# Two feed-forward layers on one core: the widening products taken two token blocks at a time, with seven products in place of eight

**Profile.** How to read it: one execution, slowest core, us unless ns; L and a number is a source line. 1 busy time by engine, 2 the same in 40 slices (tenths; PEclk the granted TensorE clock), 3 DMA queues, 4 the chain that set the end, 5 groups by cost and what they waited for, 6 DMA issues and landing times.

```text
span 2408.7 us, 29627 instructions
## 1 busy us (share of the span) xinstructions
PE 2359.9 (98%) x10470; PEld 1944.3 (81%) x10470; DVE 1446.2 (60%) x2225; ACT 544.8 (23%) x876; POOL 291.0 (12%) x146
## 2 busy tenths in 40 slices
PE   6889999999999999999999999999999999999999
PEld 4668888888888888888878888888888888888887
DVE  8776565565665655656665565565565565555654
ACT  4521121221211212212132222121121221221221
POOL 5632112022021120220410000000000000000000
PEclk8999999999999999999999999999999999999999
DMA  5510000000000000000100000000000000000000
GB/s 191 163 43 27 18 26 26 9 26 26 17 26 17 26 26 9 26 26 17 35 31 9 12 14 9 9 17 9 9 17 9 9 17 9 9 10 16 0 9 9
DMA packets 34273, 60.74 MB, mean 25 GB/s; under 512 B 3009, under 2 KB 22209, under 8 KB 34241
## 3 DMA queue, kind: packets, MB, share of 16 engines
q1 hardware_dynamic: 34240, 60.32, 7.8%
HBM read 47.99 MB, written 12.32 MB: 25 GB/s over the span
## 4 chain that ended last, share of the span: by engine, by line
PE 93%; DVE 5%; issue 1%; ACT 0%; DMA 0%; DVEq 0%; SPq 0%; ACTq 0%
PE ring L240 53%; PE X L240 23%; PE O L604 16%; DVE g_parts L956 1%; DVE g_parts L954 1%; DVE qk_parts L870 1%; DVE work L943 1%; DVE qk_parts L857 1%; PE O L240 0%; DMA qk_raw<-k 0%; PE O L494 0%; ACT work L774 0%; DVE norm L889 0%; DVE s_acc L905 0%; ACT qk_sq L710 0%
## 5 line engine op out<-in xcount | busy, mean ns | idle before, releaser
L240 PE MATMUL ring<-x_parts,gv_parts 128*128 128x502 f32 x3456 | 836.9, 392 | 0.8 <-ACT x_parts L780 0.8
L774 ACT ACTIVATE work<-ring 128x502 f32<-128x502 f32 x672 | 397.2, 591 | 1683.4 <-PE ring L240 1605.0
L240 PEld LDWEIGHTS ring<-x_parts,gv_parts 128*128 128x128 f32 x3456 | 650.7, 189 | 138.6 <-issue 1.2
L240 PE MATMUL X<-g_parts,wout_parts 128*128 128x502 f32 x2304 | 578.5, 391 | 9.4 <-DVE g_parts L956 9.4
L240 PE MATMUL ring<-v_parts,weff 128*128 128x502 f32 x2304 | 586.3, 392 | 0.8 <-issue 0.6
L240 PEld LDWEIGHTS X<-g_parts,wout_parts 128*128 128x128 f32 x2304 | 434.9, 189 | 102.2 <-DVE g_parts L956 12.0
L240 PEld LDWEIGHTS ring<-v_parts,weff 128*128 128x128 f32 x2304 | 434.8, 189 | 94.1 <-DVE work L943 3.5
L940 DVE TENSOR_TENSOR work<-work,ring 128x502 f32<-128x502 f32 x288 | 195.1, 677 | 510.6 <-PE ring L240 510.3
L604 PE MATMUL O<-p_parts,w2out_parts 128*128 128x502 f32 x1728 | 441.2, 389 | 0.6 <-DVE p_parts L954 0.6
L943 DVE TENSOR_TENSOR work<-ring,work 128x502 f32<-128x502 f32 x384 | 260.8, 679 | 268.6 <-ACT work L774 268.5
L604 PEld LDWEIGHTS O<-p_parts,w2out_parts 128*128 128x128 f32 x1728 | 324.5, 188 | 74.0 <-DVE p_parts L956 4.8
(11 more groups left out here) (75 smaller groups left out, 515.0 us busy)
## 6 DMA issues: line engine op xcount, KB each, us to landing
v_raw<-v_t SPq DMA_DIRECT2D x24, 502.0 KB, 3.6
out_t<-out_sb SPq DMA_DIRECT2D x44, 251.0 KB, 2.2
qk_raw<-q SPq DMA_DIRECT2D x24, 256.0 KB, 2.8
qk_raw<-k SPq DMA_DIRECT2D x24, 256.0 KB, 3.0
qk_raw<-q SPq DMA_DIRECT2D x15, 384.0 KB, 3.3
qk_raw<-k SPq DMA_DIRECT2D x15, 384.0 KB, 3.8
w_raw<-w_out SPq DMA_DIRECT2D x7, 512.0 KB, 3.9
w_raw<-w_in SPq DMA_DIRECT2D x4, 512.0 KB, 7.5
```

Of the source, the lines that this page charges most:

```text
L240: ins = nc.tensor.matmul(out, w[c][a], x[c][b], start=first and n == 0, stop=last and n == len(terms) - 1, skip_group_check=True)
L774: nc.scalar.activation(work[:, slot(kind, n, last), :], bank(kind, n, last), ACT.Sigmoid if kind == "p" else ACT.Tanh).then_inc(act_done, 1)
```

**Old kernel.**

- median of 3 runs: 2410.79 us (2410.14 to 2412.17)
- span of the profiled execution, first to last instruction: 2408.7 us
- difference of that span to the lowest and highest run: 1.4 to 3.5 us
- PE busy, share of the span, matmuls: 2359.9 us, 98%, 10470
- DVE busy: 1446.2 us, 60%
- ACT busy: 544.8 us, 23%
- POOL busy: 291.0 us, 12%
- mean granted TensorE clock: 0.994

**Task.**

```python
def _attn_ref(q, k, v, tau):            # B, N, C = 2, 6016, 256
    qn = q / (np.linalg.norm(q, axis=1, keepdims=True) + 1e-06)
    kn = k / (np.linalg.norm(k, axis=1, keepdims=True) + 1e-06)
    s = kn.transpose(0, 2, 1) @ qn / tau          # 256 x 256, over the channels
    a = softmax(s)                                 # with 1e-9 added to the sum
    return v @ a
def _moe_ref(x, w_in, w_out):           # 12032 tokens, 256 -> 2048 -> 256
    h = x @ w_in
    return (h - np.tanh(h)) @ w_out
def _moe2_ref(x, w_gate, w_val, w_out): # 12032 tokens, 256 -> 1536 -> 256
    return (sigmoid(x @ w_gate) * (x @ w_val)) @ w_out
reference = _moe2_ref(_moe_ref(_attn_ref(q, k, v, tau)))
```

**Patch.** Both widening products of a layer are taken for a pair of token blocks at a time, as the product of a 2 by 2 matrix of weight tiles and a 2 by 2 matrix of activation tiles (two chunks of the contraction by two blocks of tokens). A "quad" is such a product: its four results are two feature tiles by two blocks. Seven tile products (`m1` to `m7`) replace eight. They work on seven combinations of the weight tiles (`w7`, made by ACT and by POOL's `combine7` and `lo7`) and seven of the activations (`xp`, made by `x_hi`, `x_lo` and `sum1` to `sum4`). Four intermediate sums are made in PSUM: ACT copies `m1` into a second bank (`seed`) and `m5` to SBUF (`keep_m5`), DVE adds them (`u4`, `c22`), and later matmuls add to these banks.

A phase A (hidden layer) has 8 quads for each pair of blocks, a phase B (gated layer) 12. The order is now: batch 0, phase A for its 6 pairs; phase B for its 6 pairs; then batch 1 likewise. Between the phases the hidden layer's result goes out to DRAM (`x2_kept`) and comes back. The first wide weights of a phase are made while the phase before is ending (`units_at`). The HI copies move from DVE to ACT. The wide products have three PSUM banks in place of four, a fourth is for the attention; each block of the pair has two banks for its narrow products. Pieces of `weff` are 256 columns wide. Nothing is looped any more: all 240 quads are written out.

The diff, cut to its core:

```diff
...
+        def banks(s):
+            return (ring[:, 0 if s % 2 == 0 else 2, 0:N], ring[:, 1, 0:N], ring[:, 2 if s % 2 == 0 else 0, 0:N])
...
+            def load_raw(g):
...
+                for t in range(2):
+                    n = b * PER_BATCH + 2 * i + t
+                    if ph == "A":
+                        sp.dma_start(raw[:, t, :, :], v_v[:, :, bass.ds(token0(n), N)]).then_inc(raw_loaded, 16)
+                    else:
+                        sp.wait_ge(stored[t], 16 * (2 * PAIRS * b + i + 1))
+                        sp.dma_start(raw[:, t, :, :], x2_kept[:, n, :, :]).then_inc(raw_loaded, 16)
+            def store(g, t):
...
+                sp.wait_ge(evacuated[t], g + 1)
+                if ph == "A":
+                    sp.dma_start(x2_kept[:, n, :, :], out_sb[:, t, :, :]).then_inc(stored[t], 16)
...
+                if Q.q == 0 and Q.g > 0:
+                    store(Q.g - 1, 0)
+                    if Q.ph == "A":
+                        store(Q.g - 1, 1)
+                if Q.q == 1 and Q.g > 0 and Q.ph == "B":
+                    store(Q.g - 1, 1)
+                if Q.q == 1 and Q.g + 1 < ALL_PAIRS:
+                    load_raw(Q.g + 1)
...
+            def combine7(b, ph, n):
...
+                if ph == "A":
+                    pool.wait_ge(piece_evac, evacs7(u))
+                else:
+                    pool.wait_ge(w7_loaded[u % 2], loads7(u))
+                pool.tensor_tensor(r[:, 4, :], r[:, 0, :], r[:, 1, :], ALU.subtract).then_inc(t_made, 1)
+                pool.tensor_tensor(r[:, 5, :], r[:, 2, :], r[:, 0, :], ALU.subtract).then_inc(t_made, 1)
+                pool.wait_ge(t_made, 4 * u - 2)
+                pool.tensor_tensor(r[:, 6, :], r[:, 5, :], r[:, 1, :], ALU.add).then_inc(t_made, 1)
+                pool.wait_ge(t_made, 4 * u - 1)
+                pool.tensor_tensor(r[:, 7, :], r[:, 3, :], r[:, 6, :], ALU.subtract).then_inc(t_made, 1)
+            def lo7(b, ph, n):
+                u = unit(b, ph, n)
...
+                w = w7[:, place7(ph, n)]
+                for a, z in ((0, 2), (2, 4), (4, 6), (6, 7)):
+                    pool.tensor_tensor(w[:, LO, a:z, :], w7_raw[:, u % 2, 1 + a:1 + z, :],
+                                       w[:, HI, a:z, :].bitcast(F32), ALU.subtract).then_inc(w7_lo_done, 1)
...
+            for Q in quads:
+                for n in units_at(Q):
+                    combine7(*n)
+                    lo7(*n)
...
+            def wide(Q, part, c, out, first):
+                if Q.q == 0:
+                    pe.wait_ge(x_lo_done, 7 * Q.g + c + 1)
+                w = w7[:, place7(Q.ph, Q.q), :, part, :]
+                x = xp[:, place_x(Q.g, c), :, :]
+                return products(out, [(w[:, HI], w[:, LO])], [(x[:, HI], x[:, LO])], first, True)
+            def m1(Q):
+                if Q.i == 0:
+                    wait_unit(pe, unit(Q.b, Q.ph, Q.q))
+                if Q.s > 0:
+                    if quads[Q.s - 1].ph == "A":
+                        pe.wait_ge(tile11_made, hidden_before(Q.s))
...
+            def m5(Q):
+                if Q.s > 0:
+                    pe.wait_ge(tile12_made, Q.s)
+                wide(Q, 3, 2, banks(Q.s)[1], True).then_inc(m5_done, 1)
+            def m6(Q):
+                pe.wait_ge(seeded, Q.s + 1)
+                wide(Q, 5, 3, banks(Q.s)[0], False).then_inc(m6_done, 1)
+            def m2(Q):
+                wide(Q, 2, 1, banks(Q.s)[2], False).then_inc(c11_done, 1)
+            def m7(Q):
+                pe.wait_ge(u4_made, Q.s + 1)
+                wide(Q, 4, 4, banks(Q.s)[0], False).then_inc(m7_done, 1)
+            def m3(Q):
+                wide(Q, 1, 5, banks(Q.s)[1], False).then_inc(c12_done, 1)
+            def m4(Q):
+                pe.wait_ge(c22_made, Q.s + 1)
+                wide(Q, 6, 6, banks(Q.s)[0], False).then_inc(c21_done, 1)
...
+            def down22(Q):
+                pe.wait_ge(lo22_done, Q.s + 1)
+                narrow(Q, 1, 2 * Q.q, 2, BOTH, Q.q == 0, False).then_inc(down22_done, 1)
...
-            ffn_block(0, 0, first=True)
-            with nc.Fori(1, PER_BATCH - 1, engines=[ENG.PE], hint_back_edge=True) as i:
-                ffn_block(i, 0)
-            ffn_block(PER_BATCH - 1, 0, finish=True)
-            with nc.Fori(PER_BATCH, BLOCKS - 1, engines=[ENG.PE], hint_back_edge=True) as i:
-                ffn_block(i, 1)
-            ffn_block(BLOCKS - 1, 1, last=True)
...
+            for Q in quads:
+                before = quads[Q.s - 1] if Q.s > 0 else None
+                after = quads[Q.s + 1] if Q.s + 1 < TOTAL else None
+                m6(Q)
+                m2(Q)
+                if before is not None:
+                    if before.ph == "A":
+                        down22(before)
+                    else:
+                        out1(before)
+                m7(Q)
+                m3(Q)
+                if Q.ph == "A":
+                    if before is not None:
+                        if before.ph == "A":
+                            down21(before, BOTH)
+                        else:
+                            out2(before, BOTH)
+                    m4(Q)
+                    down11(Q)
+                    m1(after)
+                    down12(Q)
+                    m5(after)
+                else:
+                    if before.ph == "A":
+                        down21(before, (0,))
+                    else:
+                        out2(before, (0,))
+                    m4(Q)
+                    if after is not None:
+                        m1(after)
+                    if before.ph == "A":
+                        down21(before, (1,))
+                    else:
+                        out2(before, (1,))
+                    if after is not None:
+                        m5(after)
+                g = group_at(before) if before is not None else None
+                if g is not None:
...
+            def hi7(b, ph, n):
+                u = unit(b, ph, n)
+                if u == 0:
...
+            def x_hi(g, c):
+                if c in (0, 1, 6):
+                    act.wait_ge(raw_loaded, 32 * (g + 1))
+                    src = raw[:, c // 6, c if c < 2 else 1, :]
+                else:
+                    act.wait_ge(sums_made, 4 * g + (1, 2, 4, 3)[c - 2])
...
+            def seed(Q):
+                act.wait_ge(m1_done, Q.s + 1)
+                if Q.s > 0:
...
+                x, _, y = banks(Q.s)
+                A.activation(y, x, ACT.Copy).then_inc(seeded, 1)
+            def keep_m5(Q):
+                act.wait_ge(m5_done, Q.s + 1)
+                if Q.s > 0:
+                    act.wait_ge(c22_made, Q.s)
+                A.activation(work[:, W5, :], banks(Q.s)[1], ACT.Copy).then_inc(m5_kept, 1)
...
+            def hidden_quad(Q):
+                after = quads[Q.s + 1]
+                if Q.q == 0:
+                    x_hi(Q.g, 6)
+                tanh11(Q)
+                hi11(Q)
+                if Q.q == 0 and Q.g > 0:
+                    evacuate(Q.g - 1, 0)
+                if evac_at(Q) is not None:
+                    evac_piece(*evac_at(Q))
+                if 2 <= Q.q <= 5:
+                    x_hi(Q.g + 1, Q.q - 2)
+                g = group_at(quads[Q.s - 1]) if Q.s > 0 else None
+                if g is not None:
+                    group_sq(g)
+                tanh12(Q)
+                tanh22(Q)
+                hi12(Q)
+                tanh21(Q)
+                hi22(Q)
+                hi21(Q)
+                seed(after)
+                if Q.q == 0 and Q.g > 0:
+                    evacuate(Q.g - 1, 1)
+                if Q.q == Q.nq - 1:
+                    x_hi(Q.g + 1, 4)
+                    x_hi(Q.g + 1, 5)
+                g = group_at(Q)
+                if g is not None:
+                    group_hi(g)
+                for n in units_at(Q):
+                    hi7(*n)
+                keep_m5(after)
+                for n in wo_units_at(Q):
+                    wo_hi(*n)
+            def gated_quad(Q):
+                after = quads[Q.s + 1] if Q.s + 1 < TOTAL else None
+                nxt = Q.g + 1 < ALL_PAIRS
+                if Q.q == 0:
+                    x_hi(Q.g, 6)
+                sig1(Q)
+                if Q.q < 2:
+                    evacuate(Q.g - 1, Q.q)
+                if evac_at(Q) is not None:
+                    evac_piece(*evac_at(Q))
+                if nxt and 3 <= Q.q <= 6:
+                    x_hi(Q.g + 1, Q.q - 3)
+                for n in units_at(Q):
+                    hi7(*n)
+                second_batch(Q)
+                if nxt and Q.q == Q.nq - 1:
+                    x_hi(Q.g + 1, 4)
+                hi_p1(Q)
+                sig2(Q)
+                if after is not None:
+                    seed(after)
+                if nxt and Q.q == Q.nq - 1:
+                    x_hi(Q.g + 1, 5)
+                hi_p2(Q)
+                if after is not None:
+                    keep_m5(after)
+                for n in wo_units_at(Q):
```

(116 more changed lines are left out.)

1402 lines of the change are left out of this document (739 added, 663 removed).

**Outcome.** New time over old: 0.9508, so faster.

The changed kernel takes 2291.79 us (median of 4 runs, 2291.04 to 2294.0) against 2411.48 us: a ratio of 0.9508, with a 95% interval of 0.9497 to 0.952. It is 4.9% faster; the forecast was 2277 us, 5.5% faster, in a range from 2246 to 2340.

The account below looks back on a forecast made before the run. PE was taken as the bound: matmul count times pace, plus a head. First m6 at 106.5 us, 2069.8 of wide-pace matmuls, smaller work, clock 3, stalls 29, the end and 2.1 above span gave 2277 us, range 2246 to 2340.

Parts of the forecast that it names:

- the removal: Wide and narrow matmuls on PE: 9072 for 9792, 720 fewer at 0.2283 us, 164.4 us less.
- the undisturbed quad: Quads without extra work: no PE wait, 10.27 us in phase A, 7.53 in B, slack 0.3 to 0.9 us.
- (c): Rival, B quads: round trips longer than the assumed hops, PE waits each time, 2349 us, with A too 2400; chance 0.12.
- (d): Rival, B quads: slower than before through DVE's trip m7 to c22 to m4, 2.3 us for 1.0; chance 0.06.
- the head: Start of the kernel, before the first quad's wide products: m1 at 100.5 us, m6 at 106.5, between 103 and 111.
- term (1): 24 batch 0 quads with a score group: ACT delays and POOL's lock on DVE stall PE 14 us, between 0 and 43.
- Rival (b): Batch 0 and weight building: POOL's lock and full queues bite at their bound, 65 us more, 2342 us; chance 0.11.
- Term (2): First pair: building six units of weights beside its quads stalls PE 6 us, between 0 and 16.
- Term (3): Turns of B pairs: x_hi 5 ahead of hi_p2, and sum1 waiting for a load, cost 6 us, between 0 and 20.
- term (4): The 30 other quads that build weights: 0.1 us each, 3 us, between 0 and 15.
- the clock: PE's lower clock after idling in the head, before m1 and m6: two restarts, 3 us together.
- (f): Rival, written-out code: instruction fetching costs 0.5 us a line, 2327 us; chance 0.06.

Follow-up runs that it names:

- e5: Changed kernel with product m2 issued twice in each quad, so eight wide products for seven: 2452.71 us (one run).
- e3: Changed kernel with ACT's seed and keep_m5 of the first quad moved ahead of hi7 of weight unit 1 in the head: 2291.53 us.
- e6: Changed kernel with POOL's low part and sum of squares of a score group each one instruction of 1024 columns for four of 256: 2302.65 us (one run).
- e2: Changed kernel with the three score groups of the first pair moved to quad 0 of later pairs: 2281.48 us.
- e1: Changed kernel with win1_hi in the last gated pair of batch 0 moved from before hi_p1 to after keep_m5: 2269.73 us.
- e7: Changed kernel with win1_hi late, score groups out of the first pair, and hi7 in the gated quad moved behind keep_m5: 2247.77 us.

**Why the prediction was right, and where it missed.**

**Right: the removal.** 720 matmuls at 0.2283 were to bring 164.4; e5 gives 160.9. The sum from m6 on: 2284.94 (PE's end, 2283.31 + 1.63) - 108.10 = 2176.8, of which work is 9066 x 0.2283 + 38.6 + 19.8 + 3.3 = 2131.5. These are the forecast's own terms, which its matmul counts bear out. What is left is 45.3: the waits of 30.4, the 15.4 of clock, and 2.5 of clock right behind m6 (0.50 from 108 to 112 us, 0.94 from 112 to 120). These are 3.0 more than 45.3, so the terms of work are too large by that; which of them was not taken apart.

**Right: the undisturbed quad.** `seed` at 0.57 and `u4` at 0.69 are the reads' prices that I took, and the written-out schedule holds to 0.01 us. With that (c), and (d), which wanted 2.3 us for m7 to `c22` to m4, fell: that trip is as short as I had it, and the slacks too came out as worked out, 0.5 us at m4 and 0.6 at m6 for 0.4 and 0.5.

**Right, with its size off: the head.** m1, with the single matmul that stands ahead of it, came at 101.28 for 100.5, m6 at 108.10 for 106.5: 1.6 late. e3 shows that moving `seed` there gains nothing.

**Wrong: term (1), 14 us for the 24 score-group quads.** Those of pairs 1 to 4 cost 0 (300 of 300 us busy). The lock that I named is there: in batch 0's hidden quads `lo12` takes 0.969 on average, and 0.682 in batch 1 (DVE's groups of the changed kernel, 220 to 640 and 1300 to 1640 us):

```profile
L1319 DVE TENSOR_TENSOR gp<-work,gp 128x502 fp32r<-128x502 f32 x37 | 35.9, 969 | 1.5
...
L1319 DVE TENSOR_TENSOR gp<-work,gp 128x502 fp32r<-128x502 f32 x33 | 22.5, 682 | 3.5
```

`tile22`, the other step with two SBUF sources, is held too: it takes 0.875 in the first window and 0.672 in the second. But four steps of 256 columns let VectorE in between, though each takes 0.776 to 0.970 us and not my 0.60, and the delay stays within the slack. e6 takes the split away: `tile22` then takes 1.417 in the first window, its delay in one piece, and the quads lose time. I also read the earlier trace rows wrongly: VectorE's step there ended at 308.73, 0.5 us after POOL's at 308.19, and not with it. Rival (b) at its 65 us did not come: with POOL's instructions whole the run is 2303. The Trainium skill's page "SBUF — State Buffer", section "Who interferes with whom", has a VectorE instruction with two SBUF inputs and a GpSimd one that reads SBUF exclude each other for a whole instruction; these rows agree (1.98 us for 0.67 beside a POOL step of 2.41), and in this kernel what decided was how long POOL's instruction is.

**Term (2), the first pair: 6 forecast, 7.4 measured,** but through one thing, a group's squares on ACT behind POOL's backlog, which e2 removed.

**Term (3), the turns of the gated pairs: 6 forecast, 0 measured.** The loads took 5.1 us to land for 3.6 before, as I had feared, but PE did not wait at the turns for them or for x_hi 5.

**Wrong: term (4), "30 other quads that build weights: 0.1 each, 3".** The quads outside terms (1) to (3) cost 22.2: seven of 2.43 behind `win1_hi`, 3.9 behind hi7 at the start of the gated phases, and 1.3 (0.65 and 0.62) at the second batch's softmax, which I had not listed. My sign for a right forecast failed with it: waits named after lo12 and x_lo, in batch 0 only. Most are named after `seed`, and one of 1.94 is in batch 1. I had priced the first by the length of what is inserted and had not asked of each inserted step what it waits for. `win1_hi` waits for PE's own last piece in the same quad; e1 shows it. So the sum of the waits, 30.4 for 29 + 1.2, was right by errors that cancel.

**Wrong by size: the clock, 3 us forecast, 17.9 measured** (15.4 + 2.5). I gave two restarts their price and the stalls none. e1, e2 and e7 each gain more than the waits that they remove, by 7.2, 3.3 and 16.5 us, where the clock windows had lost 8.3, 3.6 and 15.4. The whole miss is then: head 1.6, clock 14.9, waits 0.2, end of PE to the end of the span 4.3 for 3.7, and run above span 2.6 for 2.1: 17.8, less the 3.0 by which the terms of work were too large, against 2291.8 - 2277 = 14.8. That the time came so near is in part luck: terms (1) and (3) were 20 too high, and term (4) with the clock some 34 too low.

**Right: no price for the long program.** 143 packets and 1.81 MB of instructions for 33 and 0.42, and no wait of PE on fetching in the four stretches; (f) fell. No run shows the price of a line, the 1 us and 0.5 us of my bound and of (f); they show none that PE had to wait for. The Trainium skill's page "Runtime: NRT & Kernel Launch", section "Instruction fetch mechanics", expected it mostly hidden; the trace agrees.

**What to carry to other kernels.**

When a step is put into an in-order queue, its own length is the small part: ask what it waits for, and whether that is work that the engine being fed does in the same round. Place it behind the steps that feed the bound engine (here 22 us for one step, two lines, moved). Price each wait of PE of 2 us and more with the slower clock that may follow, here about half as much again over all of them.
